# The last block's output product finished by groups of 128 tokens

### What is the reference?

```python
def _moe2_ref(x, w_in, w_out):      # x 3072 x 384, w_in 384 x 2048, w_out 2048 x 384
    h = x @ w_in
    g = np.where(h > 0.0, h, 1.0 * (np.exp(np.minimum(h, 0.0)) - 1.0))
    return (g @ w_out).astype(np.float32)
```

### What was edited?

In the last block the last two hidden products are both issued before the output products of steps 12 and 13. The output products of steps 14 and 15 are then issued group by group: both steps of group 0, both of group 1, and so on. Each group signals for itself when it is complete. ScalarE copies groups 0 and 2, VectorE groups 1 and 3, each copy waits for its own group, and each scatter waits for its own copy. The sum that each bank holds is the same. The other five blocks run as before.

```diff
--- before.py
+++ after.py
@@ -1413,12 +1413,12 @@
                                                 stop=c == DC - 1 and a == 1)
                 last.then_inc(s_hp, 1)
 
-            def output(blk, f):
+            def output(blk, f, subs=range(4)):
                 if f == 0:
                     need(pe, s_oa, blk)
                     need(pe, s_od, blk)
                 pe.wait_ge(s_gl, blk * FC2 + f + 1)
-                for s in range(4):
+                for s in subs:
                     for a, b in ((0, 0), (0, 1), (1, 0)):
                         last = nc.tensor.matmul(o_bank[s][:, 0:DM], (g_lo if a else g_hi)[:, f % 4, P * s:P * s + P],
                                                 wd2[:, b, f, :], start=f == a == b == 0, stop=f == FC2 - 1 and a == 1)
@@ -1428,11 +1428,26 @@
             for f in range(LAG):
                 hidden(0, f)
 
+            def last_block(blk):
+                for f in range(FC2 - 2 * LAG):
+                    hidden(blk, f + LAG)
+                    output(blk, f)
+                for f in range(FC2 - LAG, FC2):
+                    hidden(blk, f)
+                for f in range(FC2 - 2 * LAG, FC2 - LAG):
+                    output(blk, f)
+                for s in range(4):
+                    for f in range(FC2 - LAG, FC2):
+                        output(blk, f, [s])
+
             def body(blk):
+                if isinstance(blk, int) and blk == BLOCKS - 1:
+                    last_block(blk)
+                    return
                 for f in range(FC2):
                     if f + LAG < FC2:
                         hidden(blk, f + LAG)
-                    elif not (isinstance(blk, int) and blk == BLOCKS - 1):
+                    else:
                         hidden(blk + 1, f + LAG - FC2)
                     output(blk, f)
             over_blocks(pe, body)
@@ -1461,10 +1476,10 @@
             def store(s):
                 return nc.scalar.activation(o_rows[:, s], o_bank[s][:, 0:DM], ACT.Copy, scale=1 / SC / SC)
             over_blocks(act, body)
-            act.wait_ge(s_op, BLOCKS)
             act.wait_ge(s_out, (BLOCKS - 1) * 64)
-            store(0)
-            store(1).then_inc(s_oa, 1)
+            for s in (0, 2):
+                act.wait_ge(s_op, BLOCKS + s)
+                store(s).then_inc(s_oa, 1)
 
         @block.vector
         def _(dve):
@@ -1489,10 +1504,10 @@
             def store(s):
                 return nc.vector.tensor_scalar(o_rows[:, s], o_bank[s][:, 0:DM], 1 / SC / SC, None, ALU.mult)
             over_blocks(dve, body)
-            dve.wait_ge(s_op, BLOCKS)
             dve.wait_ge(s_out, (BLOCKS - 1) * 64)
-            store(2)
-            store(3).then_inc(s_od, 1)
+            for s in (1, 3):
+                dve.wait_ge(s_op, BLOCKS + s)
+                store(s).then_inc(s_od, 1)
 
         @block.gpsimd
         def _(pool):
@@ -1500,11 +1515,15 @@
                 need(pool, s_out, blk * 64)
                 nc.gpsimd.tensor_copy(dest[:], perm[:, bass.ds(blk * 4, 4)]).then_inc(s_place, 1)
                 pool.wait_ge(s_place, blk + 1)
-                pool.wait_ge(s_oa, blk + 1)
-                pool.wait_ge(s_od, blk + 1)
+                last = isinstance(blk, int) and blk == BLOCKS - 1
+                if not last:
+                    pool.wait_ge(s_oa, blk + 1)
+                    pool.wait_ge(s_od, blk + 1)
 
                 pool.sem_inc(s_go, 1)
                 for s in range(4):
+                    if last:
+                        pool.wait_ge(*((s_od if s % 2 else s_oa), blk + s // 2 + 1))
                     nc.gpsimd.indirect_dma_start(
                         out=out, out_offset=bass.IndirectOffsetOnAxis(ap=dest[:, s:s + 1], axis=0),
                         in_=o_rows[:, s, :], in_offset=None).then_inc(s_out, 16)
```

### What does the profiler show before the change?

How to read it: one execution, slowest core, us unless ns; L and a number is a source line. 1 busy time by engine, 2 the same in 40 slices (tenths; PEclk the granted TensorE clock), 3 DMA queues, 4 the chain that set the end, 5 groups by cost and what they waited for, 6 DMA issues and landing times. The chain is left out here.

```text
span 1015.2 us, 27398 instructions
## 1 busy us (share of the span) xinstructions
PE 892.6 (88%) x11523; PEld 606.0 (60%) x11523; DVE 565.0 (56%) x998; ACT 561.2 (55%) x1045; POOL 240.1 (24%) x291
## 2 busy tenths in 40 slices
PE   3798898989979206999999999999999999999995
PEld 3688787878865104666766676555555555555553
DVE  7677777777645625666555632544444444444442
ACT  3677677777736414666666643545454454544542
POOL 5476666656531271000000000001001010000101
PEclk9999999999998657999999999999999999999998
DMA  8144333432000267544544400000000000000000
GB/s 307 47 131 125 116 109 120 118 93 84 29 3 1 94 233 265 157 144 149 157 147 146 135 1 2 1 1 32 1 1 33 1 31 0 8 23 0 32 1 31
DMA packets 38108, 78.80 MB, mean 78 GB/s; under 512 B 3816, under 2 KB 26480, under 8 KB 38000
## 3 DMA queue, kind: packets, MB, share of 16 engines
q1 hardware_dynamic: 34928, 67.77, 21.3%
q0 software_dynamic: 3072, 9.45, 2.5%
HBM read 67.76 MB, written 9.45 MB: 76 GB/s over the span
## 5 line engine op out<-in xcount | busy, mean ns | idle before, releaser
L1411 PE MATMUL bankH<-rows_or_y,wd 128*128 128x512 f16 (+1 forms) x864 | 201.8, 379 | 1.7 <-PEq L1050 1.7
L1423 PE MATMUL bankO<-wd,gd_hi 128*128 128x384 f16 x768 | 187.4, 326 | 0.6
L1411 PEld LDWEIGHTS bankH<-rows_or_y,wd 128*128 128x128 f16 x864 | 84.5, 98 | 93.6 <-issue 1.8
L1423 PE MATMUL bankO<-wd,gd_lo 128*128 128x384 f16 x384 | 125.2, 326 | 0.0
L656 DVE CAST_PREDICATED merge<-pair_mask,bankA 128x512 f16<-128x512 uint16 x120 | 85.2, 710 | 51.6 <-PE bankA L378 51.1
L1423 PEld LDWEIGHTS bankO<-wd,gd_hi 128*128 128x128 f16 x768 | 74.6, 98 | 62.1 <-DVE gd_lo L1485 2.8
L1508 POOL DMA_INDIRECT out<-o_rows,dest x24 | 25.7, 1069 | 346.7 <-ACT o_rows L1462 290.4
L1478 DVE SCALAR_TENSOR_TENSOR gd<-hd_exp,hd 128x512 f32<-128x512 f32 x96 | 66.4, 692 | 66.8 <-ACT hd_exp L1448 66.8
L1485 DVE SCALAR_TENSOR_TENSOR gd_lo<-gd,gd_hi 128x512 f16<-128x512 f32 x96 | 66.4, 692 | 64.5 <-ACT gd_hi L1456 64.5
L1456 ACT ACTIVATE gd_hi<-gd 128x512 f16<-128x512 f32 x96 | 60.5, 630 | 69.0 <-DVE gd L1478 68.9
L1202 PE MATMUL bankM<-xs_t,we 128*128 x576 | 95.7, 316 | 1.6 <-DVE xs_t L1324 1.6
(11 more groups left out here) (199 smaller groups left out, 1634.5 us busy)
## 6 DMA issues: line engine op xcount, KB each, us to landing
kq_t<-in_kq_rows SPq DMA_DIRECT2D x24, 512.0 KB, 4.6
stage<-in_moe_w SPq DMA_DIRECT2D x24, 512.0 KB, 3.6
stage<-in_moe_w SPq DMA_DIRECT2D x32, 384.0 KB, 3.6
k_tok<-in_k_pad SPq DMA_DIRECT2D x24, 384.0 KB, 3.5
rows_or_y<-x_sorted SPq DMA_DIRECT2D x12, 385.0 KB, 6.9
k_norm<-in_k_tok SPq DMA_DIRECT2D x24, 192.0 KB, 2.5
v_in<-in_v_tok SPq DMA_DIRECT2D x24, 192.0 KB, 2.5
stage<-in_moe_w_in SPq DMA_DIRECT2D x8, 384.0 KB, 3.2
```

What stands on the lines that cost most here:

```text
L1411: last = nc.tensor.matmul(h_bank[f % 4][:, :], wd1[:, a, c, P * f:P * f + P], y_t[:, b, c, bass.ds(blk * NB, NB)], start=c == a == b == 0, ...
L1423: last = nc.tensor.matmul(o_bank[s][:, 0:DM], (g_lo if a else g_hi)[:, f % 4, P * s:P * s + P], wd2[:, b, f, :], start=f == a == b == 0, s ...
```

### How fast was the old version?

| what | value |
|---|---|
| median of 3 runs | 1015.26 us (1013.93 to 1017.53) |
| span of the profiled execution | 1015.2 us |
| PE busy | 892.6 us (88%) |
| DVE, ACT, POOL busy | 565.0, 561.2, 240.1 us |
| scatters, L1508 | 24, mean 1069 ns on POOL, 2.6 us from issue to landing in the last block |
| granted TensorE clock, 956 to 1005 us | 1.00 |

### What was expected?

TensorE sets the pace to 1004.47 us, then GpSimd's scatter queue ends last: first scatter 1003.6, last about 1007.4 against 1010.24, 2.8 us less, with 5.0 us behind it unchanged. Predicted 1012.5 us, range 1010.4 to 1014.8.

### Faster or slower?

New time over old: 0.9966, so close to no change.

| | before | changed |
|---|---|---|
| median of 15 runs each | 1015.4 us (1012.07 to 1020.83) | 1011.75 us (1009.19 to 1016.11) |
| ratio, 95% interval | | 0.9966 (0.9949 to 0.9982) |
| span of the profiled execution | 1015.2 us | 1007.2 us |

The changed kernel is faster by 0.34%, some 3.5 us. The forecast was 0.27%, 1012.5 us, so the size was close; it gave more chance to "within 0.3%" (0.52) than to "faster by over 0.3%" (0.41), and the ratio lies on the other side of that line, with an interval that covers it (0.18% to 0.51%).

A forecast was written before the change was run, and what follows sets the result against it.

The forecast's parts named there:

- The queue of GpSimd is what ends last.: End of last block: scatters follow every 1.27 us, groups every 0.97, so the last scatter begins at about 1007.4, against 1010.24.
- TensorE would idle for 0.8 us and end 0.6 later.: Last block: TensorE waits about 0.8 us for step 15's gd_lo (about 1001.6 us); the last group completes at 1005.1, 0.6 later.
- The first group would be complete 2.3 us sooner than TensorE's end was.: Last block's output products: first group complete at 1002.15 us, against TensorE's end before at 1004.47.
- The handover to GpSimd would shrink by the one copy, 0.5 us.: Before the first scatter: 1.96 us behind TensorE's end before, 1.4 to 1.5 with one copy, so it begins at 1003.6.
- Three more waits might cost half a microsecond each.: Last block's scatters: if three more waits cost half a microsecond each, 1.4 of the 2.8 us gain are left.
- The way to slower: Last block: each scatter pays 0.9 us beside 1.27, TensorE's waiting adds 0.6: 1015.8 us; slower by over 0.3% had 0.07.

### Why was the prediction right?

The change made the kernel 0.34% faster (ratio 0.9966, 0.9949 to 0.9982). The main cause is that the scatters of the last block no longer wait for the end of TensorE's work: the first begins when one group of 128 tokens is complete and copied, and the four, 1.27 us apart, run while the other groups are computed. The last scatter starts 12.34 us behind the start of `hd` of step 14, instead of 15.69, **3.35 us sooner**, and the 5.0 us behind it stay; this agrees with the 3.5 us of the times. 2.71 of the 3.35 us come from the early start of the first group and its single copy, and the other 0.64 from a shorter way from the copy to the scatter, which needs no overlap. With the scatters held back behind all copies, the order and the copies by group kept, the last one was at +15.91: nothing left. 0.63 us of this loss are the longer way, which came back with that edit, and 2.94 the overlap. Times with a plus sign below are counted from that `hd`.

- **"The queue of GpSimd is what ends last."** Right. The four scatters followed each other 1.27 us apart in both traces. With TensorE in its old order and only step 15 by groups, the last copy was done 0.69 us sooner, and the last scatter still came 0.79 later, with the first one. That kernel took 0.9964 of the time before (0.9948 to 0.9981). In the changed kernel the last copy is done at 1001.01 us and its scatter starts at 1002.16; at a handover of 0.28 it could have started at 1001.29, so the last copy had 0.87 us of slack left.
- **TensorE would idle for 0.8 us and end 0.6 later.** Right in kind and nearly in size. Hidden products 14 and 15 run back to back, but step 15's `hd` starts only 3.01 us behind step 14's; then TensorE has used up its other work and waits 0.71 us for `gd_lo`. The order alone, with nothing overlapped, had its copies start 0.74 us later than before and the last scatter 0.75, and its time was 0.9994 of before (0.9978 to 1.001). In the changed kernel the wait is on the chain that ended last: the last three matmuls of the first group, and with them its copy and all four scatters, stand behind `gd_lo` of step 15. So the activation of step 15 now sets the start of the queue. The first group is complete sooner even so. What costs nothing is TensorE's later end: the last copy starts 0.69 us later than before (+10.63 against +9.94), and its scatter doesn't wait for it.
- **The first group would be complete 2.3 us sooner than TensorE's end was.** It was 2.18: the first copy starts at +7.76 instead of +9.94. Of that, 1.40 come from taking step 15 by groups and 0.78 from pairing it with step 14. The forecast took a quarter of 1.95 us for three matmuls; the chain shows 0.68 us from the start of the first to the end of the third, since the record of the last one lasts 0.33 us, where the next would start 0.16 behind it.
- **The handover to GpSimd would shrink by the one copy, 0.5 us.** This term was mis-sized: it shrank by 1.17. One copy fewer on VectorE's path is 0.53 of it (0.49 us for one copy of ScalarE against 1.02 for two of VectorE). The other 0.64 are the time from a copy's end to the scatter: 0.92 before, 0.28 after. In the kernel before, the second of two waits stood in GpSimd's queue as an instruction of its own, together with a signal, and only behind them came the scatter. With the signal moved ahead the gap was 0.80; with one wait in place of two it was 0.28, and the last scatter came 0.64 us sooner, in a kernel that differed from the one before in nothing else. The Trainium skill, "Perfetto Trace Analysis", section "DMA Instruction — SWDGE (GPSIMD)", says that a DMA instruction of GpSimd is decoded and put into a wait queue before its semaphores are satisfied. That fits the 0.28 of the scatter that holds the wait itself; the page gives no time, and that the 0.74 us behind a split-off wait are this decoding is only argued.
- **Three more waits might cost half a microsecond each.** They cost nothing. Each was fulfilled before its scatter's turn (the three copies were done at 999.13, 999.96 and 1001.01 us, their scatters started at 999.63, 1000.89 and 1002.16), the trace has no row of the queue for any of them, and the steps stayed at 1.27 us. For three waits at that price the forecast left 1.4 us of the gain; 2.8 less 1.5 is 1.3.
- **The way to slower, by which each scatter pays the whole handover of 0.9 us again.** It did not occur, by the same 1.27 us. Its sum, 1015.8 us, added TensorE's wait once more, though the start of the first scatter from which it set out already held it.
- The sum closes: 2.18 + 0.53 + 0.64 = 3.35 us, against 2.8 forecast. The handover gave 0.67 more than forecast and the first group 0.12 less.

What the change does not explain is the rest of the 8.0 us between the two profiled executions. 4.7 us of them were there when the dense layer began, at 630.9 us before and 626.2 after. In the eight traces that start lies between 624.6 and 633.6 us, and three kernels with one and the same order of TensorE's work have 624.6, 626.5 and 630.9; from there to step 14 of the last block all eight agree within 0.02 us. So this moves from one trace to the next in the stages ahead of the dense layer, before the changed code runs. Why it moves was not tried.

### What carries over to other kernels?

At the end of a kernel, find the first moment at which a queue of fixed pace (here four scatters, 1.27 us each) can start, and bring that forward; a stall of TensorE ahead of that moment delays it, as the 0.71 us here did, while a later end of TensorE is free as long as the queue is still the last to end. Where an instruction waits for two engines, let both count up one semaphore, or see that the wait which ends last is the one that stays with the instruction, and give signals that nobody needs late ahead of it: that alone was 0.64 us here, in one trace. And compare two single traces from a common point close to the change, since the stages ahead of the dense layer moved by up to 9 us here, and the layer itself up to its last block by 0.02.

### What did the runs show that was not expected?

- A wait that GpSimd's queue holds as an instruction of its own cost 0.52 us between a copy and its scatter (0.80 against 0.28 us) when it was the last to be fulfilled, and nothing when it was fulfilled long before (0.27 us). Where two waits for copies stood together ahead of a scatter, all eight traces have a row of the queue for the one written second and none for the one written first.
- A signal between wait and scatter cost 0.12 us (0.92 against 0.80 us).
